# Turning attention rows to token order: transpositions for the whole pieces, small products for the router's columns

**Profile.** The page is one execution under the profiler, slowest core; times in us unless marked ns, Lnnn a source line. Parts: engine busy times, 40 slices in busy tenths (PEclk is TensorE's granted clock), DMA queues, the critical chain, the costliest instruction groups (busy, mean ns, idle before and its releaser), DMA issues.

```text
span 868.8 us, 16207 instructions
## 1 busy us (share of the span) xinstructions
PE 855.5 (98%) x5873; PEld 736.4 (85%) x5876; DVE 539.3 (62%) x785; ACT 506.7 (58%) x911; POOL 201.6 (23%) x279
## 2 busy tenths in 40 slices
PE   8999999999999999999999999999999999999998
PEld 5888887788888888788878998999998998999997
DVE  7777877999999999899986543233233223223222
ACT  4778886889988889889885542222223223223222
POOL 8767864831010041510010002002002002000000
PEclk9999999999999999999999999999999999999999
DMA  8677676278478458421011002002002001100000
GB/s 247 198 227 233 211 220 253 101 262 284 170 267 288 141 212 235 121 87 39 26 39 35 0 2 73 1 1 72 0 0 64 9 0 38 35 0 12 26 0 37
DMA packets 44866, 92.66 MB, mean 107 GB/s; under 512 B 4616, under 2 KB 23928, under 8 KB 40704
## 3 DMA queue, kind: packets, MB, share of 16 engines
q1 hardware_dynamic: 34752, 43.95, 17.0%
q0 software_dynamic: 9872, 47.53, 15.5%
q10 hardware_dynamic: 176, 0.31, 0.1%
HBM read 72.97 MB, written 18.81 MB: 106 GB/s over the span
## 4 chain that ended last, share of the span: by engine, by line
PE 89%; POOL 4%; DVE 2%; issue 2%; ACT 1%; DMA 0%; DVEq 0%; SPq 0%; POOLq 0%; ACTq 0%
PE banks L1051 76%; PE banks L1113 2%; PE banks L970 1%; PE banks L1058 1%; PE banks L948 1%; PE banks L859 1%; POOL pin L590 1%; PE banks L912 1%; DVE elo L1815 1%; PE banks L867 1%; PE banks L1133 1%; PE banks L1033 1%; POOL xs L616 1%; PE banks L924 1%; POOL vpool L598 1%
## 5 line engine op out<-in xcount | busy, mean ns | idle before, releaser
L1815 DVE TENSOR_TENSOR elo<-wslot,ehi 128x1024 fp32r<-128x1024 f32 x196 | 237.4, 1227 | 20.0 <-ACT ehi L1368 13.4
L1368 ACT ACTIVATE ehi<-wslot 128x1024 fp32r (+1 forms) x196 | 206.0, 1059 | 20.8 <-PE banks L1051 19.5
L1909 DVE SCALAR_TENSOR_TENSOR fg<-fraw 128x384 f32<-128x384 f32 x96 | 53.6, 558 | 219.5 <-ACT fraw L1492 219.5
L1492 ACT ACTIVATE fraw<-banks 128x384 f32<-128x384 f32 x96 | 47.2, 492 | 234.1 <-PE banks L1051 223.9
L1051 PE MATMUL banks<-zhi,winhi 128*128 (+1 forms) x384 | 131.3, 342 | 0.2 <-DVE winlo L1833 0.2
L1051 PE MATMUL banks<-zhi,winlo 128*128 (+1 forms) x384 | 129.4, 337 | 0.0
L1051 PE MATMUL banks<-zlo,winhi 128*128 (+1 forms) x384 | 128.9, 336 | 0.0
L1051 PE MATMUL banks<-wouthi,flo 128*128 128x512 f32 x288 | 114.0, 396 | 0.0
L1051 PE MATMUL banks<-woutlo,fhi 128*128 128x512 f32 x288 | 113.7, 395 | 0.0
L1051 PE MATMUL banks<-wouthi,fhi 128*128 128x512 f32 x288 | 112.2, 389 | 0.5 <-issue 0.3
L809 POOL DMA_INDIRECT out_x<-o_sb,row_tok x15 | 14.6, 975 | 318.1 <-ACT o_sb L1483 315.1
(11 more groups left out here) (238 smaller groups left out, 1448.8 us busy)
## 6 DMA issues: line engine op xcount, KB each, us to landing
wslot<-in_w POOLq DMA_DIRECT2D x24, 1024.0 KB, 6.8
wslot<-in_w SPq DMA_DIRECT2D x8, 1024.0 KB, 6.3
xr<-xs SPq DMA_DIRECT2D x25, 272.0 KB
ys<-y_sb SPq DMA_DIRECT2D x25, 256.0 KB
qb<-in_qT SPq DMA_DIRECT2D x16, 288.0 KB, 3.6
vq<-in_vtok SPq DMA_DIRECT2D x32, 144.0 KB
kb<-in_kT SPq DMA_DIRECT2D x15, 288.0 KB, 5.2
vwin<-in_vtok SPq DMA_DIRECT2D x16, 245.0 KB
```

Source lines behind the costliest of these rows:

```text
L1368: act.activation(ehi[:, ring_at(k), :], wslot[:, chunk_cols(offs[dt], matrix, half, c)], ACT.Copy).then_inc(s_ehi, 1)
L1492: act.activation(fraw[:, f % 2, :], banks[:, f % 2, 0:TB], ACT.Copy).then_inc(s_fhev, 1)
L1815: dve.tensor_tensor(elo[:, ring_at(k), :], wslot[:, chunk_cols(offs[dt], matrix, half, c)], ehi[:, ring_at(k), :].bitcast(F32), ALU.subtra ...
L1909: dve.scalar_tensor_tensor(out=fg[:, f % 2, :], in0=fraw[:, f % 2, :], scalar=0.01, in1=fraw[:, f % 2, :], op0=ALU.mult, op1=ALU.max).then ...
```

**Old kernel.**

| what | us |
|---|---|
| median of three runs | 867.75 (867.6 to 868.74) |
| span of the profiled execution | 868.8 |
| TensorE matmuls busy | 855.5 (98%) |
| VectorE, ScalarE, GpSimd busy | 539.3, 506.7, 201.6 |
| turn_rows matmuls (L970) in the chain that ended last | 1% of the span |

**Task.**

```python
out_d = sm_attn(q_d, k_d, v_d)                 # q, k, v averaged over groups of 4 tokens
out_up = np.repeat(out_d, 4, axis=2)
scores = np.where(np.abs(i - j) < 4, scale * q @ k.T, -1e9)
x = (out_up + softmax(scores) @ v)             # (4, 8, 576, 64)
x = x.transpose(0, 2, 1, 3).reshape(2304, 512)
...
xn = x / (norm(x) + 1e-6); en = emb / (norm(emb) + 1e-6)
logits = xn @ en.T / tau                       # (2304, 8)
expert_idx = argmax(logits); gate_w = softmax(logits)[expert_idx]
out[mask] = gate_w * (relu(x[mask] @ w1[e]) @ w2[e])       # for each expert
...
h = out @ w_in; result = max(0.01 * h, h) @ w_out
```

**Patch.** Each whole piece of 128 tokens is turned by one `pe.transpose` of 128x128. The products of 64 tokens then have only the 8 router columns for the whole pieces; the half piece keeps its product of 136 columns. Destinations, semaphores and everything else stay.

```diff
                 xrow = rows_bank(g, k)
+                whole = [(c, tok) for c, (t, lo, hi, tok) in enumerate(pieces(b)[k]) if hi - lo == NQ]
+                for c, tok in whole:
+                    pe.transpose(xrow[:, c * XC:c * XC + P], xT[:, g % 3, tok:tok + NQ], ident[:])
                 for c, (t, lo, hi, tok) in enumerate(pieces(b)[k]):
                     for at in range(lo, hi, QB):
-                        m = pe.matmul(xrow[at:at + QB, c * XC:(c + 1) * XC],
-                                      xT[:, g % 3, tok + at - lo:tok + at - lo + QB], turn[:, p, :],
+                        cols = slice(P if hi - lo == NQ else 0, XC)
+                        m = pe.matmul(xrow[at:at + QB, c * XC + cols.start:(c + 1) * XC],
+                                      xT[:, g % 3, tok + at - lo:tok + at - lo + QB], turn[:, p, cols],
                                       start=True, stop=True)
                 m.then_inc(s_xt, 1)
```

**Predicted.** TensorE was taken to bound the attention. Nearly equal piece costs (228 to 230 ns) plus two extra width changes at 0.05 us made about 0.1 us a step, 1.5 us over 16 steps: 869.0 us, range 864.8 to 873.0.

**Outcome.** Run time stayed within half a per cent, up by 0.37%.

| kernel | median us | runs | ratio to the kernel before, 95% interval |
|---|---|---|---|
| before | 867.83 (867.6 to 868.74) | 4 | |
| changed | 871.13 (870.71 to 872.21) | 4 | 1.0037 (1.002 to 1.0053) |

The change makes the kernel 3.3 us slower (871.13 - 867.83), 0.37% with an interval of 0.20 to 0.53%. That is well under 2%, and clear of the noise.

What follows compares the result with a forecast made beforehand.

Steps and rivals of the forecast that it cites:

- the forecast's way to a faster end: Small products alternating between column halves follow at 15 ns, not 27, saving 3 us; with free switches about 864.8 us.
- slow tail: In `turn_rows`, weight loads not hidden behind 8 columns, at 50 ns a record: 6 us more, 875 us.
- 0.1 us a step, 1.5 us in all: Attention's predicted growth: about 0.01 us plus 2 x 0.05 for width changes a step, over 16 steps.
- The bank hand-over to ScalarE: In the attention, the bank passes to ScalarE later after the change; claimed to add nothing.

**Why the prediction was right or wrong.**

The main cause: each call of `turn_rows` now goes from 128-column stationary operands to 64-column ones once more, and TensorE loses about 0.13 us each time. The kernel took 871.13 us after and 867.83 before, 3.3 us more, and a typical attention step grew by 0.18 us (odd batches) or 0.23 us (even ones), which over 16 steps adds up to the same 3.3 us. With the replacement in the first call of a step only, small products first (no extra change of width) took 7.17 us a step and transpositions first, with the same instructions, 7.30; before it was 7.20. The second call, changed as well, adds 0.09 us to the 7.17 in odd batches and 0.14 in even ones.

- *TensorE sets the pace of the attention, so its time reaches the end nearly whole.* Right. With each small product made twice, 7.0 us of an expected 7.4 arrived in the whole time (878.14 us). (ScalarE had 2.88 us free in one stretch of 20 us, not 3 or more as was read, which changes nothing.)
- *A whole piece costs 228 ns before, as four matmul records at 57 ns.* Near: a call with three whole pieces takes 0.85 us and one with two 0.61, which makes 0.24 us a piece.
- *A transposition costs 122 ns.* Near: where what follows is 128 wide, two take 0.27 to 0.28 us with the way to the next line, a little over the 0.244 of the sum. In the changed kernel the products start 0.26, 0.37 and 0.47 us after one, two and three transpositions begin, so a further one costs 0.10 to 0.11 us.
- *A small record costs 27 ns, so the piece comes to 230 ns, as much as before.* Nearly right. It took 27.4 ns by the whole time with the products doubled and 29 ns in the traces, so 238 ns a piece by this sum; by the calls, 0.92 us with three whole pieces and 0.70 with two, it is 0.22. (The 25 ns read for bf16 records of 8 columns is 0.07 / 3 = 23 ns.) The 15 ns on which the forecast's way to a faster end rests, and the 50 ns of its slow tail, came from no row, and neither was seen. The Trainium skill, "TensorE: Matmul & The Clock Gate", Back-to-back issue gap, has about 60 cycles (25 ns) as the least for 1 to 64 columns; the 27 to 29 ns of these f32 records agree, and 15 ns lie under it.
- *The extra change of operand width costs 0 to 0.1 us, taken as 0.05.* This is the step that failed, by its size. The term was made from the 0.15 us by which the line behind the old products started late, and that is a change of width too, but the new one was taken at a third of it. Behind two transpositions the 64-wide products start 0.126 us later than 2 x 122 ns, in both calls; the order of the same instructions alone moves a step by 0.12 to 0.13 us. The Trainium skill, "TensorEngine Tiling (Array Packing)", Key Properties, says that a change of tiling mode drains the engine; the trace agrees in that it shows a pause, of 0.126 us for this change and about 0.24 us for one there and back, and of only about 0.03 us behind two transpositions where the products are 128 wide as well.
- *0.1 us a step, 1.5 us in all.* The sum is rounded down: 0.01 + 2 x 0.05 is 0.11 us a step, 1.8 us in all, 869.5 us. By the measured terms, the pieces add 4 x (0.238 - 0.228) = 0.04 us a step, the two gaps 2 x 0.126 = 0.25, and 0.07 to 0.11 comes back, since the line behind 8-column products follows sooner than behind 136-column ones (0.10 us against 0.15 in the second call of an odd batch). In an even batch's second call nothing comes back, since the half piece with its 136 columns still ends the call. That makes 0.18 to 0.23 us, twice the forecast. What comes back was not in the prediction.
- *The bank hand-over to ScalarE adds nothing.* The traces agree: TensorE's wait for the copy to `x_sb` is 0.5 us in all, in one place, before and after.

So 869.0 us was forecast and 871.13 came, inside the range of 864.8 to 873.0, which was wide enough for a rise more than twice the forecast's. That it came no further off is in part luck: with the two gaps alone put at 0.126 us, the prediction's sum gives 0.26 us a step and 872.0 us. What comes back takes 1.4 us off that, and the dearer pieces add 0.5, which makes 871.1. The prediction held no change for the likeliest case at 0.37 and slower at 0.35, and didn't say how small a change still is none. The interval leaves no doubt of a slower kernel, by less than 2%. In either reading the outcome was one that it held likely, but it didn't see that the loss was to be counted on.

**What to carry to other kernels.**

Price a replacement on TensorE in three parts: records, what one of them takes in a row of its kind, and each change of the stationary operand's width, here about 0.13 us from 128 to 64 columns. Put a new kind of work where its neighbours already have its width: with the small products ahead of the transpositions, and a 128-wide line behind them, there was no extra change to pay for (7.17 us a step against 7.20 before). That order was tried for the first call only; whether the second can be ordered so too, where a 64-wide line follows, was not tried. Where TensorE never idles, a loss shows in no busy share, so read the distance between the starts of the same line in successive steps.

**What was not expected of the hardware.**

With the router's columns of a whole piece made by one product of 128 tokens in place of two of 64, an f32 record with 8 moving columns costs 98 to 110 ns with a stationary operand of 128 columns. With one of 64 it costs 29 ns in the changed kernel, where such records alternate between two halves. Half as many wide records thus cost 1.7 to 1.9 times as much (2 x 98 or 2 x 110 against 4 x 29 ns a piece), and that kernel took 871.87 us, no less than the changed one.

The granted clock fell in some executions, of the kernel before too (one took 876.65 us). In one execution of the kernel with transpositions and products by turns, TensorE was busy 0.40 of 2 us, then not at all for 2 us, and the clock went to its lower level of 1.2 GHz (0.50) in that stretch. Windows of that execution, columns: stretch, busy time of TensorE's matmuls, of its weight loads, of VectorE, ScalarE and GpSimd, TensorE clock, DMA share, GB/s:

```profile
16.00:18.00 2.00, 0.40 (x2) 0.00 (x0) 1.97 (x4) 1.28 (x5) 1.46 (x3) 1.00 1.01 202
18.00:20.00 2.00, 0.00 (x0) 0.00 (x0) 1.07 (x3) 0.00 (x0) 1.74 (x3) 0.68 1.11 238
20.00:22.00 2.00, 1.60 (x8) 1.28 (x8) 0.26 (x1) 0.50 (x1) 2.00 (x4) 0.50 0.89 201
...
90.00:92.00 2.00, 2.00 (x33) 1.64 (x33) 0.00 (x0) 1.31 (x5) 0.29 (x1) 0.50 0.02 8
```

It stayed there for some 70 us, from 30 us on with TensorE busy all the time, and was back at full (1.00) in the window from 94 us. The execution took 913.5 us where the others took 879.7 to 880.1. Why it stayed so long in this one, and for under 4 us in one of the changed kernel with small products first in the first call, isn't known.
